# Moving the scaling of the windows' probabilities from POOL to ACT in a fused attention and two-layer kernel

**Trace summary.** One profiled execution on the slowest core, in us unless ns is written; L12 is line 12 of the kernel. 1 busy time (PEld: TensorE's weight loads), 2 busy tenths in 40 slices (PEclk: granted clock), 3 DMA queues, 4 the chain that ended last, 5 costly groups with the idle time before them and its releaser, 6 DMA issues.

```text
span 1078.8 us, 18391 instructions
## 1 busy us (share of the span) xinstructions
PE 1026.3 (95%) x5760; PEld 822.7 (76%) x5760; DVE 844.9 (78%) x1294; ACT 711.1 (66%) x1354; POOL 499.8 (46%) x550
## 2 busy tenths in 40 slices
PE   5789999898899999999999999999899999999998
PEld 4666777667677788888888888766788888888886
DVE  7588888796879878777779588699578699588783
ACT  5666665584566668666687577595477596587763
POOL 5459875027867600699602656103655204555000
PEclk9899999999999999999999999999999999999999
DMA  9958877955867888476786433665433775533673
GB/s 315 312 166 255 258 254 220 290 180 165 266 200 240 264 236 268 123 240 215 249 258 190 156 98 96 209 193 169 157 102 98 224 240 157 156 96 115 195 211 102
DMA packets 191247, 214.12 MB, mean 198 GB/s; under 512 B 19120, under 2 KB 166576, under 8 KB 191152
## 3 DMA queue, kind: packets, MB, share of 16 engines
q1 hardware_dynamic: 191152, 212.95, 63.7%
HBM read 165.68 MB, written 46.14 MB: 196 GB/s over the span
## 4 chain that ended last, share of the span: by engine, by line
PE 72%; DVE 10%; issue 3%; ACT 3%; POOL 3%; DMA 2%; SPq 1%; ACTq 0%; DVEq 0%
PE ps L775 23%; PE ps L776 23%; PE ps L777 23%; POOL wr L1032 3%; DVE hl L1488 2%; PE ps L757 2%; DMA wraw<-w_scr 2%; DVE wr L1408 1%; DVE s L1433 1%; PE ps L732 1%; PE ps L745 1%; DVE xraw L992 1%; DVE s L1477 1%; ACT wr L1141 1%; DVE wprob L1374 1%
## 5 line engine op out<-in xcount | busy, mean ns | idle before, releaser
L1032 POOL TENSOR_TENSOR wr<-wraw,wr 128x256 fp32r<-128x256 f32 x376 | 355.4, 974 | 455.9 <-ACT wr L1141 454.5
L1488 DVE TENSOR_TENSOR hl<-s,hl 128x512 fp32r<-128x512 f32 x336 | 232.3, 705 | 69.2 <-ACT hl L1215 68.5
L775 PE MATMUL ps<-xs,wr 128*128 128x512 f32 x672 | 269.9, 402 | 10.8 <-POOL wr L1032 5.5
L775 PE MATMUL ps<-hl,wr 128*128 128x512 f32 x672 | 267.9, 399 | 9.1 <-DVE hl L1488 5.6
L777 PE MATMUL ps<-xs,wr 128*128 128x512 f32 x672 | 263.6, 392 | 0.0
L776 PE MATMUL ps<-xs,wr 128*128 128x512 f32 x672 | 263.4, 392 | 0.0
L777 PE MATMUL ps<-hl,wr 128*128 128x512 f32 x672 | 262.9, 391 | 0.0
L776 PE MATMUL ps<-hl,wr 128*128 128x512 f32 x672 | 262.8, 391 | 0.0
L1141 ACT CAST wr<-wraw 128x512 fp32r<-128x512 f32 (+1 forms) x356 | 207.0, 594 | 74.5 <-DMA wraw<-w_scr 53.7
L1215 ACT CAST hl<-s 128x512 fp32r<-128x512 f32 x336 | 201.0, 620 | 46.2 <-PE ps L777 43.2
L775 PEld LDWEIGHTS ps<-hl,wr 128*128 128x128 f32 x672 | 126.6, 188 | 49.6 <-issue 23.7
(11 more groups left out here) (71 smaller groups left out, 1087.7 us busy)
## 6 DMA issues: line engine op xcount, KB each, us to landing
wraw<-w_scr SPq DMA_DIRECT2D x384, 128.0 KB, 2.7
wraw<-in_w SPq DMA_DIRECT2D x288, 128.0 KB, 2.3
wr<-l_scr SPq DMA_DIRECT2D x192, 128.0 KB, 2.8
quarter<-in_w SPq DMA_DIRECT2D x32, 512.0 KB, 5.0
w_scr<-quarter SPq DMA_DIRECT2D x32, 512.0 KB, 3.9
l_scr<-wr SPq DMA_DIRECT2D x96, 128.0 KB, 2.3
wqk<-in_qk SPq DMA_DIRECT2D x32, 320.0 KB, 3.3
wv<-in_v SPq DMA_DIRECT2D x32, 192.0 KB, 3.6
```

What stands on the lines that cost most here:

```text
L775: pe.matmul(ps, w_hi, x_hi_, start=first, stop=False, skip_group_check=True)
L1032: pool.tensor_tensor(wr[:, n % WR, LO, :], wraw[:, n % WR, LO, :], wr[:, n % WR, HI, :].bitcast(F32), ALU.subtract).then_inc(w_lo, 1)
L1488: dve.tensor_tensor(hl[:, m % HR, LO, :], src[:, :], hl[:, m % HR, HI, :].bitcast(F32), ALU.subtract).then_inc(g_lo, 1)
```

**Timings so far.**

- median of 3 runs: 1081.07 us (1078.92 to 1081.61)
- profiled execution, its own time: 1080.56 us
- its span: 1078.8 us
- granted TensorE clock, mean: 0.988
- busy: PE / DVE / ACT / POOL: 1026.3 / 844.9 / 711.1 / 499.8 us

**Reference program.**

```python
for c in range(nc):                       # chunks of 32 queries
    k_ctx = k[:, :, l_start:r_end]        # 16 left, 8 right of the chunk
    k_full = np.concatenate([mem_k, k_ctx], axis=2)
    v_full = np.concatenate([mem_v, v_ctx], axis=2)
    scores = scale * np.matmul(q_c, k_full.transpose(0, 1, 3, 2))
    scores = scores - np.max(scores, axis=-1, keepdims=True)
    a = np.exp(scores)
    a = a / (np.sum(a, axis=-1, keepdims=True) + 1e-09)
    out[:, :, c_start:c_end] = np.matmul(a, v_full)
...
h = x @ w_in;  g = h - np.tanh(h);  x = g @ w_out
h = x @ w_in;  g = np.maximum(h, 0.0) + alpha * np.minimum(h, 0.0);  return g @ w_out
```

**Modification.** The division moves from POOL to ACT. It becomes four scalings of 128x96, one for each pair with its own reciprocal of each row as scale, and its lag is 5 steps instead of 4. On ACT it stands behind the exponential of its step and ahead of the copy of the transposes.

```diff
-EXP_LAG, SUM_LAG, DIV_LAG, TURN_LAG, MIX_LAG = 2, 3, 4, 8, 9
+EXP_LAG, SUM_LAG, DIV_LAG, TURN_LAG, MIX_LAG = 2, 3, 5, 8, 9
...
-            def window_divide(v):
-                pool.wait_ge(w_rcp, v + 1)
-                p = wprob[:, v % 3, :, :]
-                pool.tensor_tensor(p, p, prcp[:, v % PR, 0:PAIRS].unsqueeze(2).to_broadcast([128, PAIRS, KEYS]),
-                                   ALU.mult).then_inc(w_prob, 1)
...
-                        for v in windows_due(b, 7 * p + at, DIV_LAG):
-                            window_divide(v)
...
-                            for v in windows_due(b, k, DIV_LAG):
-                                window_divide(v)
...
+            def window_divide(v):
+
+                act.wait_ge(w_rcp, v + 1)
+                for n in range(PAIRS):
+                    p = wprob[:, v % 3, n, :]
+                    a = act.mul(p, p, prcp[:, v % PR, n:n + 1])
+                a.then_inc(w_prob, 1)
...
             def windows(b, k):
                 for v in windows_due(b, k, EXP_LAG):
                     window_exp(v)
+                for v in windows_due(b, k, DIV_LAG):
+                    window_divide(v)
                 for v in windows_due(b, k, TURN_LAG):
                     window_take_probT(b, v)
```

**Effect.** Slower: a run takes 2.2% more time than it did.

| | before | after |
|---|---|---|
| median | 1080.88 us (1078.92 to 1081.61, 4 runs) | 1104.61 us (1103.56 to 1106.1, 4 runs) |
| profiled execution, its own time | 1080.56 us | 1103.56 us |
| its span | 1078.8 us | 1101.8 us |
| granted TensorE clock, mean | 0.988 | 0.984 |
| busy: PE / DVE / ACT / POOL | 1026.3 / 844.9 / 711.1 / 499.8 us | 1027.2 / 839.2 / 743.6 / 467.7 us |

The ratio is 1.0225, 95% interval 1.0206 to 1.0245: slower by 23.7 us, and clear of noise.

A forecast was written before the change was run, and what follows sets the result against it. TensorE was taken to bound the kernel where the change acts; 32 windows, each 1.07 us of scalings less 0.25 us of slack, add 26 us to 1081 us, giving 1107 us, range 1092 to 1121.

The forecast's parts named there:

- the sum: TensorE's standing before its mix over 32 windows: 32 x (1.07 - 0.25) = 26 us, from 1081 to 1107 us.
- four scalings for 1.07 us: On ACT, four scalings a window at a pitch of 0.27 us, from exponentials of that shape: 34 us in all.
- slack of 0.25 us: Between the end of ACT's copy of the transposed probabilities and TensorE's mix: 0.25 us in two places, none at 342.73.
- The mechanism: ACT does four scalings ahead of the copy TensorE needs; the copy comes 1.07 us later and TensorE stands 0.8 us.
- gates and bank copies behind them: Behind the scalings on ACT: they move equally while TensorE stands, nothing added; if gates hold TensorE too, 34 us and more.
- POOL's freed work: 32 multiplications of 0.83 us leave POOL, counted as nothing because its time goes mostly into waiting for ACT.

**Why the kernel got slower, and why the prediction was right.**

The change moves the division of 32 attention windows from POOL to ACT as 128 scalings. It took the kernel from 1080.9 to 1104.6 us, where 1107 us were predicted with a range of 1092 to 1121.

**The main cause.** The change puts 1.06 us of scalings on ACT in the step in which ACT also takes the copy of the transposed probabilities and, in many of these steps, a gate (the tanh of the first layer) right behind it. That place, and not the added work, costs the 23.7 us: with the same 128 scalings on ACT one step later the kernel took 1077.9 us, ratio to before 0.9989 (0.9969 to 1.001).

**How it reaches TensorE.** As predicted, ACT does the scalings ahead of the copy that TensorE's mix (the product with v) needs. TensorE's time before the mix rose from 5.2 to 25.4 us, which is 20.2 of the 23.0 us between the two spans. The clock, which the prediction left out, covers the rest: from 75 to 430 us TensorE's granted clock fell to 1.2 GHz four times instead of twice, each time after TensorE had stood for 1.6 us or more, and 6.8 us of clock were lost instead of 3.4. Only two of these four waits were before a mix.

**The term of the sum.** The prediction took four scalings for 1.07 us, from exponentials of the same shape; they take 1.06. It gave every window a slack of 0.25 us, read from two mixes of three, which leaves 0.82 us of standing, 26 us in all. Measured are 20.2 / 32 = 0.63 us a window. Windows are not alike. In the kernel before the copy ends 0.10 to 0.71 us ahead of its mix, 0.36 us on average. In the changed kernel TensorE stands up to 2.95 us before some mixes, and before nine of the 32 it stands 0.05 us or not at all; before the last three the copy still ends 0.35 us or more ahead of the mix. The slack of 0.25 us is the term that was mis-sized. The mechanism was right; that the sum came so near has luck in it: the standing was counted 5.8 us too high, and the clock, which was not counted, made up 3.4 of them.

**What stands behind the scalings.** The prediction added nothing for the gates and bank copies behind them, since TensorE stands meanwhile anyway. In the changed kernel that holds: DVE stood 24.3 us for the gates instead of 11.9, and TensorE's time before the transposes did not rise. But it hid a second way to TensorE. With the scalings moved behind the copy and still ahead of the gate, the kernel took 1095.6 us, and only 9 of the 24 us came back. The wait before the mix fell from 25.4 to 8.0 us; DVE's wait for ACT's gate stayed at 23.2 us, TensorE's time before the transposes doubled from 5.4 to 10.7 us, and 10.2 us of clock were lost. In the timeline ACT and DVE hand work to each other in a ring, ACT's gate to DVE's subtraction to DVE's next addition to ACT's next gate, and a copy that the transposes need hangs on it. One step later the scalings stand behind that gate, and DVE's wait is 13.6 us. Of the 14.2 us by which this kernel's span exceeds the span before the change, the ring's way shows in 5.3 us before the transposes; 2.8 us are before the mix, and 6.8 us of clock are the largest part. That the ring is behind the 5.3 us, and behind some of the clock, is read from the waits and the timeline. No kernel was run that moves the scalings behind the gate within the same step, so the gate's share is not shown apart from that of the step.

**POOL.** The prediction counted nothing for POOL's freed work. With POOL's multiplications put back behind ACT's scalings, so that the probabilities are divided twice, the kernel took 1106.7 us, ratio 1.0238 (1.0208 to 1.0267), which can't be told from the changed kernel's 1.0225 (1.0206 to 1.0245).

**The lag.** The change also moves the division from 4 to 5 steps behind the scores. On POOL that alone cost about 4 us (1084.2 us, ratio 1.0033, 1.0012 to 1.0054), and in its profile TensorE waited twice, 3.3 us in all, for POOL's multiplication before the transposes. With the division on ACT no such wait is in the profile. The prediction had not looked at it, and for the changed kernel did not have to.

**The amount.** With two of the four scalings on ACT the kernel took 1092.9 us, about half of the loss. That time fits a delay less some slack and a proportional load alike. TensorE's time before the mix, which rose by 7.1 us for two scalings and by 20.2 us for four, fits the delay less a slack, in one profiled execution of each.

**What to carry to other kernels.**

An engine that is busy 62% of a stretch has room on average, but work moved to it should be placed by what stands next in its queue: list which of the next instructions another engine waits for, and try the new work behind the last of them. When a wait goes and the time comes back only in part, look for another engine that still waits as long as before; here DVE's wait for ACT's gate stayed at 23 us and gave it away. And moving a stage by one step of a software pipeline is a cheap trial: here it was the difference between 24 us lost and none that could be measured.

**What the runs showed of the hardware.**

TensorE's clock gives short waits a second price. In the kernel with the scalings behind the copy TensorE stood 2.29 us before the transposes at 336.04, and then (slices of 1 us):

```profile
336.00:337.00 1.00, 0.96 (x7) 0.91 (x8) 0.80 (x2) 1.00 (x3) 0.00 (x0) 1.00 0.94 333
337.00:338.00 1.00, 1.00 (x4) 0.80 (x3) 0.00 (x0) 1.00 (x4) 0.00 (x0) 0.52 0.16 53
338.00:339.00 1.00, 1.00 (x8) 0.35 (x9) 0.10 (x1) 1.00 (x4) 0.00 (x0) 0.50 0.06 16
```

In the kernel before, the wait at the same place was 1.47 us, with no fall behind it. A wait of this length does not always bring one: after 2.46 us at 203.89 in the changed kernel, and after 2.76 us at 252.30 in the kernel before, the clock stayed at 2.4 GHz. The Trainium skill (TensorE: Matmul & The Clock Gate, "What's actually happening") names the same two levels, 1.2 and 2.4 GHz, and lets recent activity choose between them; the traces agree. From 75 to 430 us the profiled executions of the seven kernels of this study lost 0.0 to 10.2 us to it, so a few microseconds of a difference between such kernels can be clock alone.
